# One recurrent step's orders on all engines, keys to the step's end from the rotated keys, and the angle by a sign

### Which function is being tuned?

```python
# q, k, v, a_re, a_im: (4, 8, 768, 48)
mag = np.sqrt(a_re * a_re + a_im * a_im)
scale = np.minimum(mag, 0.999) / (mag + 1e-06)
a_re_n, a_im_n = (a_re * scale, a_im * scale)
for t in range(S):
    ar, ai = (a_re_n[:, :, t, :, None], a_im_n[:, :, t, :, None])
    new_re = ar * S_re - ai * S_im
    new_im = ar * S_im + ai * S_re
    kv = np.einsum('bhd,bhe->bhde', k[:, :, t], v[:, :, t])
    S_re, S_im = (new_re + kv, new_im)
    y[:, :, t] = np.einsum('bhd,bhde->bhe', q[:, :, t], S_re)
...
# experts: 3072 tokens of 384, 8 experts of 384x1024x384; tokens with x @ w_skip > 0 alone
y[mask] = gate_w[mask, None] * (np.maximum(xc[mask] @ w1[e], 0.0) @ w2[e])
...
# dense block: 384 -> 768 -> 384
h = np.maximum(np.maximum(x @ w1, x @ w2), x @ w3)
return (h @ w_out).astype(np.float32)
```

### What does the change do?

- TensorE's order of a step is set anew. The two halves of the scores, which stood at the end of one round and near the start of the next, stand in one round with the gates, two groups of turned queries and the sums of the logs between them. The second half of the outputs moves one round later. Other wide products (turns of queries and keys, sums) are spread in between.
- The keys to the step's end were made of the plain keys: one product with the growth to the end, one rotation. They are made of the rotated keys by one product with another growth. For this the constant triangle `behind` begins at the middle of each block of 16 positions.
- The angle: a comparison and two fused operations on VectorE become a sign on ScalarE, one fused operation on VectorE and an addition on ScalarE.
- The orders of ScalarE and VectorE are set anew; ScalarE changes its table four times in a round in the place of five; VectorE's loop begins at 0 and has a round more.

Constants, semaphores and waits of the loads follow. In the loops of ScalarE and VectorE the removed lines are left out below.

```diff
@@ -425,42 +425,41 @@
             pe.wait_ge(const_step, CONSTS)
             for i in range(-1, N + 2):
                 if i - 2 in STEPS:
+                    outputs(i - 2, 1)
                     keys_values(i - 2, 1)
                     turn_outputs(i - 2, 0)
                     turn_outputs(i - 2, 1)
+                if i in STEPS:
+                    turn_queries(i, 0)
+                    turn_queries(i, 1)
+                if i - 1 in STEPS:
+                    scores(i - 1, 0)
+                if i - 2 in STEPS:
+                    gates(i - 2)
+                if i in STEPS:
+                    turn_queries(i, 2)
+                if i + 1 in STEPS:
+                    sums_of_logs(i + 1)
+                if i in STEPS:
+                    turn_queries(i, 3)
                 if i - 1 in STEPS:
                     scores(i - 1, 1)
-                if i - 2 in STEPS:
-                    gates(i - 2)
-                if i in STEPS:
-                    turn_keys(i, 0)
+                if i + 1 in STEPS:
+                    sums_behind(i + 1)
                 if i - 1 in STEPS:
                     outputs(i - 1, 0)
-                if i in STEPS:
-                    turn_queries(i, 0)
-                    turn_queries(i, 1)
                 if i + 1 in STEPS:
-                    sums_of_logs(i + 1)
+                    sums_in_spans(i + 1)
+                if i in STEPS:
+                    turn_keys(i, 0)
+                    turn_keys(i, 1)
+                if i + 1 in STEPS:
+                    sums_of_angles(i + 1)
                 if i - 1 in STEPS:
                     keys_values(i - 1, 0)
                 if i in STEPS:
-                    turn_queries(i, 2)
-                    turn_queries(i, 3)
-                if i + 1 in STEPS:
-                    sums_behind(i + 1)
-                if i in STEPS:
-                    turn_keys(i, 1)
                     turn_keys(i, 2)
-                if i + 1 in STEPS:
-                    sums_in_spans(i + 1)
-                if i in STEPS:
                     turn_keys(i, 3)
-                if i - 1 in STEPS:
-                    outputs(i - 1, 1)
-                if i + 1 in STEPS:
-                    sums_of_angles(i + 1)
-                if i in STEPS:
-                    scores(i, 0)
 
 
             pe.wait_ge(list_step, HOT)
@@ -649,10 +648,20 @@
                 act.wait_ge(tangent_ready, m + 1)
                 act.activation(square[:, :, :], square[:, :, :], ACT.Arctan).then_inc(half_angled, 1)
 
+            def side_of_axis(m):
+                act.wait_ge(load_a[m % 2], 64 * (m // 2 + 1))
+                if m > 0:
+                    act.wait_ge(side_turned, m)
+                act.activation(on_right[:, :, :], a_re_tok[m % 2][:, :, :], ACT.Sign, bias=least[:, :]).then_inc(side_ready, 1)
+
             def copy_logs(m):
                 act.wait_ge(la_ready, m + 1)
                 act.activation(la[:, :, 1, :], la[:, :, 0, :], ACT.Copy).then_inc(la_copied, 1)
 
+            def whole_angle(m):
+                act.wait_ge(side_turned, m + 1)
+                act.activation(angle[:, :, :], root[:, :, :], ACT.Identity, bias=quarter_pi[:, :]).then_inc(angle_ready, 1)
+
             def size_of_turns(m):
                 act.wait_ge(turns_ready, m + 1)
                 act.activation(root[:, :, :], turns[m % 2][:, :, :], ACT.Abs).then_inc(turns_abs, 1)
@@ -660,15 +669,15 @@
             def sine(m):
                 act.wait_ge(turns_ready, m + 1)
                 if m > 1:
+                    act.wait_ge(q_rotated, m - 1)
                     act.wait_ge(k_rotated, m - 1)
-                    act.wait_ge(key_end_step, key_ends_before(m - 1))
                 act.activation(rotation[m % 2][:, 1, :, :], turns[m % 2][:, :, :], ACT.Sin, scale=TWO_PI).then_inc(sine_ready, 1)
 
             def cosine(m):
                 act.wait_ge(turns_abs, m + 1)
                 if m > 1:
+                    act.wait_ge(q_rotated, m - 1)
                     act.wait_ge(k_rotated, m - 1)
-                    act.wait_ge(key_end_step, key_ends_before(m - 1))
                 act.activation(rotation[m % 2][:, 0, :, :], root[:, :, :], ACT.Sin, scale=-TWO_PI, bias=half_pi[:, :]).then_inc(cosine_ready, 1)
 
             def in_banks(t):
@@ -740,62 +749,61 @@
             act.wait_ge(const_step, CONSTS)
             for i in range(-1, N + 3):
                 if i - 1 in STEPS:
+                    angles_set()
+                if i - 1 in STEPS:
+                    sine(i - 1)
+                    cosine(i - 1)
+                if i - 3 in STEPS:
+                    take_outputs(i - 3, 1)
+                    take_turned_outputs(i - 3, 0)
+                    take_turned_outputs(i - 3, 1)
+                if i in STEPS:
+                    logs_set()
+                if i in STEPS:
+                    log_of_square(i)
+                    root_of_square(i)
+                    inverse_root(i)
+                    correction(i)
+                if i - 1 in STEPS:
+                    take_queries(i - 1, 0)
                     take_queries(i - 1, 1)
+                if i in STEPS:
+                    side_of_axis(i)
+                    log_of_divisor(i)
+                if i - 1 in STEPS:
+                    take_queries(i - 1, 2)
+                if i in STEPS:
+                    growth_of_queries(i)
+                    growth_of_keys(i)
+                    inverse_divisor(i)
+                    copy_logs(i)
+                    growth_to_end(i)
+                if i in STEPS:
+                    angles_set()
+                if i in STEPS:
+                    half_angle(i)
+                if i in STEPS or i - 3 in STEPS:
+                    logs_set()
+                if i - 3 in STEPS:
+                    gate_exp(i - 3)
+                if i - 1 in STEPS:
+                    take_queries(i - 1, 3)
+                if i in STEPS:
+                    whole_angle(i)
+                    growth_in_spans(i)
+                if i - 1 in STEPS:
+                    take_keys(i - 1, 0)
                 if i - 2 in STEPS:
                     take_outputs(i - 2, 0)
...
                 if i - 1 in STEPS:
                     take_keys(i - 1, 1)
+                if i + 1 in STEPS:
+                    squares(i + 1)
+                if i - 1 in STEPS:
                     take_keys(i - 1, 2)
                     take_keys(i - 1, 3)
                 if i in STEPS:
...
                     size_of_turns(i)
...
 
             def split_w1(t):
                 act.wait_ge(ex_w1_in[t % 2], 16 * KC * (t // 2 + 1))
@@ -914,12 +922,6 @@
                 vec.scalar_tensor_tensor(out=square[:, :, :], in0=square[:, :, :], scalar=LEAST_SQUARE, in1=side[:, :, :], op0=ALU.max,
                                          op1=ALU.add).then_inc(summed_square, 1)
 
-            def left_half(m):
-                vec.wait_ge(load_a[m % 2], 64 * (m // 2 + 1))
-                if m > 0:
-                    vec.wait_ge(left_shared, m)
-                vec.tensor_scalar(left[:, :, :], a_re_tok[m % 2][:, :, :], 0.0, None, ALU.is_lt).then_inc(left_ready, 1)
-
             def divisor(m):
                 vec.wait_ge(rooted, m + 1)
                 vec.tensor_tensor(length[:, :, :], length[:, :, :], root[:, :, :], ALU.add).then_inc(divisor_made, 1)
@@ -942,17 +944,11 @@
                 vec.wait_ge(divisor_inverted, m + 1)
                 vec.tensor_tensor(square[:, :, :], a_im_tok[m % 2][:, :, :], square[:, :, :], ALU.mult).then_inc(tangent_ready, 1)
 
-            def share_of_left(m):
+            def angle_by_side(m):
                 vec.wait_ge(half_angled, m + 1)
-                vec.wait_ge(left_ready, m + 1)
-                vec.scalar_tensor_tensor(out=root[:, :, :], in0=square[:, :, :], scalar=-QUARTER_PI, in1=left[:, :, :], op0=ALU.add,
-                                         op1=ALU.mult).then_inc(left_shared, 1)
-
-            def whole_angle(m):
-                vec.wait_ge(left_shared, m + 1)
-                vec.wait_ge(divisor_logged, m + 1)
-                vec.scalar_tensor_tensor(out=angle[:, :, :], in0=root[:, :, :], scalar=-2.0, in1=square[:, :, :], op0=ALU.mult,
-                                         op1=ALU.add).then_inc(angle_ready, 1)
+                vec.wait_ge(side_ready, m + 1)
+                vec.scalar_tensor_tensor(out=root[:, :, :], in0=square[:, :, :], scalar=-QUARTER_PI, in1=on_right[:, :, :], op0=ALU.add,
+                                         op1=ALU.mult).then_inc(side_turned, 1)
 
             def in_banks(t):
                 return t.rearrange("p (b h) d -> p b (h d)", b=2)
@@ -1000,16 +996,12 @@
             def keys_to_end(m):
                 if not with_state(m):
                     return
-                grow = grow_end[m % 2]
-                vec.wait_ge(load_qk[m % 2], 64 * (m // 2 + 1))
+                vec.wait_ge(k_rotated, m + 1)
                 vec.wait_ge(grown_end, m + 1)
```

(113 more changed lines are left out.)

31 lines of the change are left out of this document (2 added, 29 removed).

### What did one profiled run look like?

One profiled execution on the slowest core, in us unless ns is written; L12 is line 12 of the kernel. 1 busy time (PEld: TensorE's weight loads), 2 busy tenths in 40 slices (PEclk: granted clock), 3 DMA queues, 4 the chain that ended last, 5 costly groups with the idle time before them and its releaser, 6 DMA issues.

```text
span 994.3 us, 21528 instructions
## 1 busy us (share of the span) xinstructions
PE 878.8 (88%) x9314; PEld 782.0 (79%) x9314; DVE 551.3 (55%) x742; ACT 469.2 (47%) x636; POOL 65.7 (7%) x86
## 2 busy tenths in 40 slices
PE   0578999989898999999549999987999999999997
PEld 0357889778777888889449999975898989898987
DVE  2388797895899779845355867631314141323231
ACT  4678686776878668731124555521212121212211
POOL 3000000000000000000022334210000000000000
PEclk9997797897889779866559999996999999999999
DMA  7141405315413540151274656402010101000000
GB/s 143 32 81 34 82 2 112 83 34 111 108 50 73 112 99 18 49 204 70 75 274 150 215 176 229 161 26 96 1 45 20 42 23 33 32 24 9 24 9 33
DMA packets 155047, 79.31 MB, mean 80 GB/s; under 512 B 128131, under 2 KB 149404, under 8 KB 154946
## 3 DMA queue, kind: packets, MB, share of 16 engines
q1 hardware_dynamic: 152898, 72.39, 26.4%
q0 software_dynamic: 2048, 5.46, 1.6%
HBM read 61.36 MB, written 17.32 MB: 79 GB/s over the span
## 4 chain that ended last, share of the span: by engine, by line
PE 80%; issue 6%; DMA 4%; ACT 4%; DVE 4%; SPq 1%; POOL 0%; POOLq 0%; DVEq 0%; ACTq 0%
PE bank L590 8%; PE scores L574 8%; PE sums_bank L574 7%; PE bank L574 7%; PE bank L513 7%; PE bank L385 6%; PE bank L331 5%; PE bank L384 4%; PE sums_bank L312 3%; PE bank L399 3%; DMA arena<-x_rows,arena 3%; PE sums_bank L298 3%; PE bank L422 2%; PE scores L367 2%; PE scores L358 2%
## 5 line engine op out<-in xcount | busy, mean ns | idle before, releaser
L1016 DVE TENSOR_TENSOR arena<-arena 96x512 f32<-96x512 f32 (+1 forms) x96 | 98.4, 1083 | 3.8 <-ACT arena L707 2.3
L886 ACT ACTIVATE ffn_h_high<-arena 128x512 fp32r<-128x512 f32 x36 | 22.8, 632 | 155.0 <-DVE arena L1317 155.0
L385 PE MATMUL bank<-arena 128*128 128x48 f32 x384 | 89.5, 336 | 0.0
L707 ACT ACTIVATE arena<-bank 96x512 f32<-96x512 f32 x96 | 54.0, 587 | 64.7 <-PE bank L331 64.7
L384 PE MATMUL bank<-arena 96*128 96x48 f32 x320 | 76.4, 328 | 0.9 <-ACT arena L723 0.9
L331 PE MATMUL bank<-ident,arena 128*96 128x128 f32 x384 | 68.6, 331 | 9.3 <-DVE arena L981 8.7
L385 PEld LDWEIGHTS bank<-arena 128*128 128x128 f32 x384 | 76.3, 255 | 0.0
L331 PEld LDWEIGHTS bank<-ident,arena 128*96 128x96 f32 x384 | 55.7, 164 | 18.3 <-DVE arena L981 10.3
L358 PE MATMUL scores<-arena 96*32 96x32 f32 x1536 | 59.9, 206 | 10.9 <-issue 7.9
L1314 DVE TENSOR_TENSOR arena<-bank,arena 128x512 f32<-128x512 f32 x18 | 12.4, 691 | 98.2 <-PE bank L574 98.2
L384 PEld LDWEIGHTS bank<-arena 96*128 96x128 f32 x320 | 64.7, 250 | 1.1 <-issue 1.0
(11 more groups left out here) (205 smaller groups left out, 2370.1 us busy)
## 6 DMA issues: line engine op xcount, KB each, us to landing
arena<-in_moe_w SPq DMA_DIRECT2D x24, 512.0 KB, 5.1
arena<-in_moe_w SPq DMA_DIRECT2D x8, 1536.0 KB, 7.6
x_rows<-arena SPq DMA_DIRECT2D x24, 192.5 KB, 2.8
arena<-in_a_re SPq DMA_DIRECT2D x24, 192.0 KB, 3.8
arena<-in_a_im SPq DMA_DIRECT2D x24, 192.0 KB, 3.8
arena<-in_q SPq DMA_DIRECT2D x24, 192.0 KB, 3.8
arena<-in_k SPq DMA_DIRECT2D x24, 192.0 KB, 3.8
arena<-in_v SPq DMA_DIRECT2D x24, 192.0 KB, 3.6
```

Source lines behind the costliest of these rows:

```text
L385: ins = pe.matmul(y, a_mats[:, hh, :], v_tok[n % 2][:, hh, :], start=(c == 0), stop=True)
L707: act.activation(dst[m % 2][0:2 * D, 4 * g4:4 * g4 + 4, :].rearrange("p a t -> p (a t)"), tr_bank[turn[kind, 4 * m + g4]][0:2 * D, :], ACT ...
L1016: return vec.tensor_tensor(dst, src, factors[m % 2][0:2 * D, :, col:col + count].unsqueeze(3).to_broadcast([2 * D, HH, count, 16]), ALU.mult)
```

### What were the times without the change?

| what | value |
|---|---|
| median of 3 runs | 999.32 us (991.12 to 1002.42) |
| the profiled execution's own time | 996.06 us |
| its span | 994.3 us |
| busy over the span | TensorE 878.8 us, weight load 782.0, VectorE 551.3, ScalarE 469.2 |
| chain that ended last, by engine | TensorE 80%, issue 6%, DMA 4%, ScalarE 4%, VectorE 4% |
| steps of the recurrence | about 35 to 430 us of the span |
| draining of the last steps and lists of tokens | about 430 to 511 us |
| experts and dense block | from there to the end |

### What was predicted before the run?

The prediction took TensorE to bound the steps, at a mean granted clock of 0.83. From 999 us it took 11 steps x 2.5 = 27 us and added 4 us for the drain: 976 us, range 942 to 1004.

### Did it help?

The kernel now needs 3.9% more time.

The kernel after takes 1040.2 us (median of 4 runs, 1035.99 to 1041.39), against 998.74 us of the kernel before beside it: a ratio of 1.039, with a 95% interval of 1.0339 to 1.0441. It is slower by about 41 us.

The account below looks back on a forecast made before the run.

Parts of the forecast that it names:

- The step that failed: In each step, wide products between the score halves leave less at the low clock; 2.5 us a step, 27 us over 11.
- the 6 us that a full clock would give: In each step, the most to be gained if all of it ran at 2.4 GHz: about 6 us.
- The wait at the turned queries: At the turned queries TensorE waits for angle, sine and rotation through VectorE and ScalarE; in the slower case 1 us more a step.
- the strongest way to the other side: In the steps, clock falls as before, idle time replacing narrow products, each loses 1 us: 1014 us; slower by over 1% had 0.16.
- The drain: After the last steps, it grows by one half of the scores and outputs, about 4 us.
- The relief of VectorE: In each step VectorE loses one product and one fused pass, going from 28.3 to about 26.5 us, so doesn't bind alone.

### Why was the prediction wrong?

I forecast 976 us, 23 us less than before, with a range up to 1004; it is 1040.2 us.

**The main cause** is the clock of TensorE in the recurrence steps: the new order makes it fall about twice a step in the place of once (19 falls against 9 in nine steps). The same products (5119 and 5120 recorded in nine steps) keep TensorE busy 321.64 us instead of 296.86, at a mean granted clock of 0.78 instead of 0.85; 17.4 us of each step lie at 1.2 GHz instead of 10.6, and a step takes 38.9 us instead of 35.5. That is 30.2 of the 45.3 us by which the span grew, 24.8 of them slower products and 5.4 more idle time. Most of the rest, 15.65 us, is the drain of the last steps. The orders do it and not the algebra: with the new algebra in the old orders the kernel took 1006.92 us beside 1005.34.

What the low level (1.2 GHz) costs is seen in single steps, before and then after (TensorE by windows: window, length, busy us, clock, DMA share, GB/s):

```profile
166.74:200.98 34.24, 31.97 (x578) 0.90 0.32 73
...
340.53:378.25 37.72, 35.57 (x578) 0.82 0.36 75
```

```profile
132.82:169.34 36.52, 32.42 (x581) 0.90 0.34 77
169.34:211.45 42.11, 39.93 (x580) 0.72 0.30 68
```

Before, four of nine steps have a clock of 0.89 or 0.90 and take 33.2 us on average, five have 0.81 or 0.82 and take 37.4. After, steps at 0.70 to 0.73 are five of nine; four of them take 40.7 to 42.1 us, and the fifth, with fewer products (532), 34.9. In the rows shown the products are as many (578 to 581), and the busy time goes with the clock: 32.0 and 32.4 us at 0.90, before and after, 35.6 at 0.82 and 39.9 at 0.72. But the one step of after at 0.90 still takes 36.5 us, 2.3 more than its like of before: 1.0 us is a wait for the rotated queries, which the step of before doesn't have, and 0.8 us longer stalls in and behind the scores (2.95 us against 2.15).

**The step that failed: "the change parts the two halves of the scores by wide products, so that less should fall into the low level", worth 2.5 us of a step.** Those 2.5 us were a share, taken from no row, of the 6 us that a full clock would give; what came is 6.8 us more of each step at the low level. The reading of the profile behind it was sound: the low level follows the scores and their stall of about 2 us, and costs several us of a step. What I didn't do is look at the rest of the new order with the same eyes. Before, the narrow work from the first scores to the first outputs was one run, one fall followed it, and the low level lay on work that has to be done once anyway. The new order makes two such runs: one from the second scores through the first outputs (48 columns) and the spans (sums of the logs over blocks of positions, 29 columns), and one of keys by values, second outputs, keys by values again and the turn of the round (the end of one pass of TensorE's loop and the start of the next), whose wide sums have gone to the middle of the round. At this second run the kernel after has 7 falls in nine steps, 4 of them with no idle time in the 8 us ahead. In the kernel after with its first scores moved ahead of the turned queries there were 7, again 4 of them with no idle time ahead; wide products of no use, put among the second outputs alone, brought these to 1 and the low level from 16.7 to 12.1 us of a step. The same kind of products in the wait behind the outputs left 4, all with no idle time ahead. So for the second outputs it is shown that the narrow run makes the falls, in 4 of 7 with no wait to help it. It isn't the whole: with those products the clock fell behind the first scores and the gates in most steps. For the scores and the spans it is only argued, from the order in the trace: 5 of the 19 falls come at the spans, from the end of the first outputs to the turned keys behind them, 7 of 16 with wide products among the second outputs, and none of the 9 of before, where wide turned keys stand ahead of the spans. It is not shown, since no run changed what stands at the spans, and the two kernels that moved a half of the scores made new waits (4.2 and 4.3 us of idle time in a step, against 3.1 of after). What order of the scores would keep the clock stays open.

The Trainium skill (TensorE: Matmul & The Clock Gate, section "HAM oscillation — how this bites in real kernels") tells falls of this clock in a running kernel as the work of idle gaps. The 7 falls behind a stall in the scores agree with that in kind, though the stalls, 0.9 to 2.95 us, are shorter than the waits of about 3 to 5 us in that section's example; 7 others of the 19 falls in the nine steps of after don't, for TensorE was busy through the 8 us ahead of them, to within 0.1 us. There the measurement decides.

**The wait at the turned queries** I had as the strongest way to the other side, 1 us of a step and 1014 us. Its place was right, and its size about so. In the nine steps TensorE's waits for other engines rose from 1.5 to 12.0 us, 1.2 us more of a step. Two of them make most of it: the turns of the outputs wait for ScalarE's copy, and those of the queries for VectorE's rotation (what waits, for what: us in all, times, longest).

```profile
PE bank L408 <- ACT arena L732: 6.6, 3, 2.8
PE bank L331 <- DVE arena L977: 4.5, 6, 1.0
```

With the first scores put ahead of the turned queries, TensorE's idle time in nine steps went from 28.07 to 23.98 us, the step from 38.9 to 37.9 us, and the kernel took 1029.22 us (a ratio of 1.0165 to the kernel before beside it, against 1.039), at an unchanged clock of 0.78. Wrong was that the clock would then fall "as before", and that the wait was only for the rotation (the second row). Its larger part is the first row: in three of the nine steps the turns of the outputs wait for ScalarE's copy of the second outputs, which the new order has put behind sine and cosine.

**The drain** I sized at 4 us more, for one half of scores and outputs. It is 15.65 us: 90.64 against 74.99, with 10.6 us more busy time for 30 more products, and 5.0 us more idle. Every kernel with the new orders had a drain of 88 to 97 us, whatever its clock there (0.60 to 0.71), and those with the old ones, the scores moved or not, 73 to 76 us. So it belongs to the orders; how much of it is the clock and how much the chain of the last steps was not taken apart.

**The relief of VectorE** was sized rightly and worth nothing: its busy time in the nine steps fell from 261.94 to 243.66 us, 2.0 us of a step where I had 1.8. The algebra alone in the old orders took 1006.92 us beside 1005.34 (ratio 1.0055, 1.0002 to 1.0108). VectorE doesn't bind in these steps, where TensorE is busy 92% of the time.

### What carries over to other kernels?

Where TensorE binds and its clock falls in every step, write down for a new order which runs of narrow products it makes, the 48-column ones with no gap between them included, and count the falls: one run that is followed by one fall went with less time at the low level here (10.6 us of a step) than the same work spread into two (17.4). An order that brings the consumer of a long chain nearer to its source must also say what TensorE does in the meantime: TensorE's waits for other engines rose from 1.5 to 12.0 us in nine steps. Work taken from an engine that doesn't bind (2.0 us of VectorE in each step) moves nothing.

### What did the runs show of the hardware?

- The granted clock of TensorE fell with the engine busy in every recorded us: in the kernel after, through the 48-column outputs and keys by values the windows of 260 to 264 and 264 to 268 us are both 4.00 of 4.00 us busy, and the clock goes from 1.00 to 0.51 at 268 us.

```profile
260.00:264.00 4.00, 4.00 (x32) 0.85 0.01 2
264.00:268.00 4.00, 4.00 (x41) 1.00 0.00 0
268.00:272.00 4.00, 3.64 (x21) 0.51 0.48 94
```

- The "issue" stalls of TensorE go with loads of its instructions: each of the 16 stalls over 1 us in the nine steps of both kernels ends 1.2 to 1.6 us after a 16 KB load on the DMA queue "instruction" has landed (41 loads start in nine steps of before, in which TensorE's records are 10238 products and weight loads). That TensorE waits for these instructions is read from the times and not tested.
- Added work can be nearly free through the clock: 14 products of 128 columns in each step, 1.6 us of it at full clock, left the step at 37.6 us instead of 37.9, with 12.1 us of it at 1.2 GHz instead of 16.7.
- A higher mean clock is not a shorter time: with 16 wide products, 1.8 us at full clock, in the wait behind the outputs, a wait that only three of nine steps have, the clock of the steps was 0.83 instead of 0.78, and the step 38.8 us instead of 37.9.
